# Attention stage of a fused kernel: split fp32r products replaced by plain fp32 ones on half arrays, value products in two bursts a pair

## The diff under test

- q, k, v, the probabilities and their transposes stay plain fp32. No high or low parts are made, so the conversions on ScalarE, VectorE and GpSimd for them go.
- Both heads of a pair share the array. Scores of a 128-query step: head 0 multiplies on array rows 0 to 63 and head 1 on rows 64 to 127, alternating (4 matmuls of 288 columns); the fifth step takes one 128-row product (2 matmuls). Value products: head 0 fills output rows 0 to 63, head 1 rows 64 to 127.
- Transposes are split by rows: queries 0 to 63 of a step (upper) and 64 to 127 (lower) are transposed by separate instructions of 64 rows, alternating, into different PSUM banks. ScalarE evicts the upper ones with psX (640 columns), VectorE the lower ones (512 columns), and the transposes of a step wait for both evictions of the step before.
- q and k of the next pair are prepared once, in step 0; the scores of that step wait for both copies.
- The value products of a pair come in two bursts, of all five key tiles and both heads: queries 256 to 575 in step 1 of the next pair, queries 0 to 255 in step 3. One ScalarE copy evicts each.
- The fifth step's normalisation on GpSimd is three operations instead of one. q, k and v land in double buffers and are loaded once instead of twice (q, k).

The core of the diff; removed code is that of the listing above.

```diff
+def load_qk(sp, a, b, c, par):
+    for e in range(2):
+        src = a.q[b, 2 * c + e]
+        sp.dma_start(a.qraw[:, par, 0:QT - 1, e, :], src[0:(QT - 1) * P, :].rearrange("(t p) d -> p t d", p=P)).then_inc(a.qk_in[par], 16)
+        sp.dma_start(a.qraw[e * ST:(e + 1) * ST, par, QT - 1, e, :], src[(QT - 1) * P:S, :]).then_inc(a.qk_in[par], 16)
+    src = a.k[b, 2 * c]
+    sp.dma_start(a.kraw[:, par, 0:QT - 1, 0, :], src[0:(QT - 1) * P, :].rearrange("(t p) d -> p t d", p=P)).then_inc(a.qk_in[par], 16)
+    sp.dma_start(a.kraw[0:ST, par, QT - 1, 0, :], src[(QT - 1) * P:S, :]).then_inc(a.qk_in[par], 16)
+    src = a.k[b, 2 * c + 1]
+    sp.dma_start(a.kraw[0:ST, par, 0, 1, :], src[S - ST:S, :]).then_inc(a.qk_in[par], 16)
...
+    SP_ = QT * P
     GROUPS = ((0, 2 * P), (2 * P, S))
-    q2 = sb("q2", [P, 2, 2, SP_], F32R)
-    k2h, k2l = sb("k2h", [P, 2, 2, S], F32R), sb("k2l", [P, 2, 2, S], F32R)
-    v2 = sb("v2", [P, 2, QT, 2, 2 * D], F32R)
+    q2, k2 = sb("q2", [P, 2, SP_], F32), sb("k2", [P, 2, S], F32)
+    HQ = P // 2
     t = sb("t", [P, 2, 2, S], F32)
     tmin = sb("tmin", [P, 2, 2], F32)
-    prob = sb("prob", [P, 2, 2, S], F32)
-    pth, ptl = sb("pth", [P, 2, QT - 1, S], F32R), sb("ptl", [P, 2, QT - 1, S], F32R)
-    pxh, pxl = sb("pxh", [P, S], F32R), sb("pxl", [P, S], F32R)
+    prob = sb("prob", [P, 2, 2 * S], F32)
+    FULL = 2 * (QT - 1)
+    SLOTS = FULL + 2
+    pt = sb("pt", [P, 2, SLOTS, S], F32)
     rsum, rinv = sb("rsum", [P, 2, 2], F32), sb("rinv", [P, 2, 2], F32)
...
+    psS, xT = a.psS, a.xT
     qraw, kraw, vraw, qk_in, v_in = a.qraw, a.kraw, a.vraw, a.qk_in, a.v_in
     bias, bias_in = a.bias_t, a.bias_in
...
+    psB, psO = a.psTO[:, 0, :], a.psTO[:, 3, :]
+    psAX = a.psTO[:, 1:3, :].rearrange("p b n -> p (b n)")[:, 0:SLOTS * HQ]
+    psA, psX = psAX[:, 0:FULL * HQ], psAX[:, FULL * HQ:SLOTS * HQ]
+    prep_tr, q_ok, k_ok = sem("prep_tr"), sem("q_ok"), sem("k_ok")
...
-    MIX = {0: (-1, 1, 0), 1: (-1, 1, 1), 3: (0, 0, 0), 4: (0, 0, 1)}
-    PREP = {0: (0, 1), 1: (2, 3)}
...
+    MIX = {1: (1, 1, tuple(range(QT))), 3: (0, 0, tuple(range(QT)))}
+    DONE = {1: (1, 1), 3: (0, 0)}
...
+                if not (isinstance(n, int) and n < 2):
+                    sp.wait_ge(prep_tr, n * 2 - 2)
+                load_qk(sp, a, b, c, b % 2)
             def load_values(b, c):
...
+                n = c * B + b
+                if not (isinstance(n, int) and n < 2):
+                    sp.wait_ge(mixed, n * 2 - 2)
+                load_v(sp, a, b, c, b % 2)
...
             def norm(n, par, qt, first=False):
                 w, step = (par + qt) % 2, n * QT + qt
                 pool.wait_ge(inv_ok, step + 1)
                 if not first:
...
+                    pool.wait_ge(turned, step * 2 - 2)
+                if qt == 0 and not first:
+                    pool.wait_ge(normed, norms(n - 1, QT - 1, 1))
+                if qt < QT - 1:
+                    for e in range(2):
+                        pool.tensor_tensor(prob[:, w, e * S:(e + 1) * S], t[:, w, e, :], rinv[:, w, e:e + 1].broadcast_to([P, S]), ALU.mult).then_inc(normed, 1)
+                    return
+                pool.tensor_tensor(prob[0:ST, w, 0:S], t[0:ST, w, 0, :], rinv[0:ST, w, 0:1].broadcast_to([ST, S]), ALU.mult).then_inc(normed, 1)
+                pool.wait_ge(normed, n * NORMS + 2 * qt + 1)
+                pool.tensor_tensor(prob[ST:P, w, 0:S - ST], t[ST:P, w, 0, ST:S], rinv[ST:P, w, 0:1].broadcast_to([ST, S - ST]), ALU.mult).then_inc(normed, 1)
+                pool.tensor_tensor(prob[ST:P, w, S:S + ST], t[ST:P, w, 0, 0:ST], rinv[ST:P, w, 0:1].broadcast_to([ST, ST]), ALU.mult).then_inc(normed, 1)
...
+            def prep_q(n, par):
+                act.wait_ge(prep_tr, n * 2 + 1)
+                act.activation(q2[:, par, :].rearrange("p (t h i) -> p h t i", h=2, i=HQ),
+                               psS[:, 0, :].rearrange("p (h z) -> p h z", h=2)[:, :, 0:QT * HQ].rearrange("p h (t i) -> p h t i", i=HQ),
+                               ACT.Copy, scale=-SCALE).then_inc(q_ok, 1)
...
+            def keep(n, par, qt):
+                act.wait_ge(turned, n * 2 * QT + 2 * qt + 2)
+                if qt < QT - 1:
+                    act.activation(pt[:, par, :, qt * P:qt * P + HQ], psAX.rearrange("p (k q) -> p k q", q=HQ), ACT.Copy).then_inc(ptA_ok, 1)
+                else:
+                    act.activation(pt[:, par, 0:QT - 1, qt * P:S], psA[:, 0:(QT - 1) * HQ].rearrange("p (k q) -> p k q", q=HQ), ACT.Copy).then_inc(ptA_ok, 1)
+            def out(n, grp):
...
+                act.wait_ge(mixed, n * 2 + grp + 1)
+                hold(act, a.passed)
+                act.activation(xT[:, ds(n * S + c0, c1 - c0)], psO[:, 0:c1 - c0], ACT.Copy).then_inc(o_ev, 1)
...
+                    keep(n, par, qt)
                     if qt < QT - 2 or not last:
                         exp(*later(n, par, qt, 2), 0)
...
+                    if qt == 0 and not last:
+                        prep_q(n + 1, 1 - par)
                     if qt < QT - 2 or not last:
                         exp(*later(n, par, qt, 2), 1)
...
+                    if qt in DONE and not (first and DONE[qt][0]):
+                        out(n - DONE[qt][0], DONE[qt][1])
...
+            def prep_k(n, par):
+                dve.wait_ge(prep_tr, n * 2 + 2)
+                dve.tensor_copy(k2[:, par, 0:S - ST].rearrange("p (t h i) -> p h t i", h=2, i=HQ),
+                                psS[:, 1, :].rearrange("p (h z) -> p h z", h=2)[:, :, 0:(QT - 1) * HQ].rearrange("p h (t i) -> p h t i", i=HQ))
+                dve.tensor_copy(k2[:, par, S - ST:S], psS[:, 1, (QT - 1) * HQ:QT * HQ]).then_inc(k_ok, 1)
...
+            def keep(n, par, qt):
+                if qt < QT - 1:
+                    dve.wait_ge(turned, n * 2 * QT + 2 * qt + 1)
+                    dve.tensor_copy(pt[:, par, 0:FULL, qt * P + HQ:(qt + 1) * P], psB.rearrange("p (k q) -> p k q", q=HQ)).then_inc(ptB_ok, 1)
                 else:
...
+                    dve.wait_ge(turned, n * 2 * QT + 2 * qt + 2)
+                    dve.tensor_copy(pt[:, par, QT - 1:FULL, qt * P:S], psB[:, 0:(QT - 1) * HQ].rearrange("p (k q) -> p k q", q=HQ))
+                    dve.tensor_copy(pt[0:ST, par, FULL, qt * P:S], psX[0:ST, 0:HQ])
+                    dve.tensor_copy(pt[ST:P, par, FULL, qt * P:S], psX[ST:P, HQ:P]).then_inc(ptB_ok, 1)
...
                     more, most = qt < QT - 1 or not last, qt < QT - 2 or not last
...
                     if more:
                         sums(*later(n, par, qt, 1))
...
                     if most:
                         add_bias(*later(n, par, qt, 2), 0)
...
                         add_bias(*later(n, par, qt, 2), 1)
...
+                    keep(n, par, qt)
+                    if qt == 0 and not last:
+                        prep_k(n + 1, 1 - par)
...
+            def prep(n, par, j):
+                raw = (qraw, kraw)[j]
                 for tt in range(QT):
...
+                    for h in range(2 if tt < QT - 1 or j == 0 else 1):
+                        rows = slice(h * HQ, (h + 1) * HQ)
+                        last = pe.transpose(psS[:, j, h * 512 + tt * HQ:h * 512 + (tt + 1) * HQ], raw[rows, par, tt, :, :].rearrange("p e d -> p (e d)"), a.ident[rows, rows])
                 last.then_inc(prep_tr, 1)
...
+            def scores(n, par, qt):
+                c = slice(qt * P, (qt + 1) * P)
+                if qt == QT - 1:
+                    for s in range(2):
+                        last = pe.matmul(psS[:, 0, s * 512:s * 512 + HS], q2[:, par, c], k2[:, par, s * HS:(s + 1) * HS], start=True, stop=True)
+                    last.then_inc(scored, 2)
                     return
...
-                ops = [(h, k) for h in ((e,) if units(qt) == 2 else (0, 1)) for k in (k2h, k2l)]
                 for s in range(2):
-                    for z, (h, k) in enumerate(ops):
-                        last = pe.matmul(psS[:, e, s * 512:s * 512 + HS], q2[:, par, h, c], k[:, par, h, s * HS:(s + 1) * HS],
-                                         start=(z == 0), stop=(z == len(ops) - 1))
-                last.then_inc(scored, 2 // units(qt))
+                    for e in range(2):
+                        rows = slice(e * D, (e + 1) * D)
+                        last = pe.matmul(psS[:, e, s * 512:s * 512 + HS], q2[rows, par, c], k2[rows, par, s * HS:(s + 1) * HS], start=True, stop=True)
+                        if s == 1:
+                            last.then_inc(scored, 1)
             def turn(n, par, qt, first=False):
...
+                upper, lower = slice(0, HQ), slice(HQ, P)
+                def upper_turn(z, at):
+                    return pe.transpose(psAX[:, z * HQ:(z + 1) * HQ], p[upper, at:at + P], a.ident[upper, upper])
+                def lower_turn(z, at):
+                    return pe.transpose(psB[:, z * HQ:(z + 1) * HQ], p[lower, at:at + P], a.ident[lower, lower])
+                def lower_last():
+                    pe.wait_ge(upper_x, step + 1)
```

(63 more changed lines are left out.)

## What the kernel has to compute

```python
B, H, S, D = 4, 8, 576, 64            # batch, heads, sequence, head size
scores = scale * np.matmul(q, k.transpose(0, 1, 3, 2))   # scale = 1/sqrt(D)
h = np.maximum((psi_rel / psi_i)[..., None] @ w1 + b1, 0.0)
scores = scores + (h @ w2).transpose(2, 0, 1)[None]      # bias of query, key and head
attn = np.exp(scores - scores.max(-1, keepdims=True))
attn = attn / (attn.sum(-1, keepdims=True) + 1e-09)
out = np.matmul(attn, v)              # then feed-forward and experts on out
```

## The kernel as it stood

| | before |
|---|---|
| time, median of 3 (lowest to highest) | 1116.57 us (1115.66 to 1118.41) |
| profiled execution: its time / its span | 1115.46 us / 1113.7 us |
| PE busy | 1018.3 us (91%), 6053 matmuls |
| PE weight loads busy | 858.5 us (77%) |
| VectorE busy | 591.9 us (53%) |
| ScalarE busy | 548.1 us (49%) |
| GpSimd busy | 328.4 us (29%) |
| mean granted TensorE clock | 0.968 |

### Its profile

One profiled execution on the slowest core, in us unless ns is written; L12 is line 12 of the kernel. 1 busy time (PEld: TensorE's weight loads), 2 busy tenths in 40 slices (PEclk: granted clock), 3 DMA queues, 4 the chain that ended last, 5 costly groups with the idle time before them and its releaser, 6 DMA issues. The chain is left out here.

```text
span 1113.7 us, 20156 instructions
## 1 busy us (share of the span) xinstructions
PE 1018.3 (91%) x6053; PEld 858.5 (77%) x6054; DVE 591.9 (53%) x1309; ACT 548.1 (49%) x1141; POOL 328.4 (29%) x377
## 2 busy tenths in 40 slices
PE   3899689999999999889999999999839999999996
PEld 1355578878778888889989898989727887888875
DVE  7787488998998898863121212121285412531123
ACT  3566388888888888842212121212125523532233
POOL 4000155555555555611111120202141222212121
PEclk7899899999999999999999999999959999999998
DMA  7342523532542542140000000013008331641110
GB/s 249 137 170 99 171 65 77 138 95 63 129 108 60 126 117 64 38 116 19 10 20 9 19 9 28 0 60 119 29 11 338 119 116 50 210 152 38 47 35 28
DMA packets 137444, 97.13 MB, mean 87 GB/s; under 512 B 103548, under 2 KB 111868, under 8 KB 137406
## 3 DMA queue, kind: packets, MB, share of 16 engines
q1 hardware_dynamic: 133886, 85.91, 25.9%
q0 software_dynamic: 3520, 10.75, 2.9%
HBM read 76.30 MB, written 21.12 MB: 87 GB/s over the span
## 5 line engine op out<-in xcount | busy, mean ns | idle before, releaser
L489 POOL TENSOR_TENSOR prob<-t,rinv 128x576 f32<-128x576 f32 x144 | 162.7, 1149 | 152.2 <-DVE rinv L626 143.9
L834 POOL TENSOR_TENSOR hlo<-prod,hhi 128x384 fp32r<-128x384 f32 x48 | 49.1, 1024 | 254.0 <-ACT hhi L853 254.0
L520 ACT ACTIVATE t<-t,tmin 128x576 f32<-128x576 f32 x144 | 111.2, 772 | 4.5 <-DVE tmin L597 2.0
L597 DVE CUSTOM_DVE_ANT_0 t<-psS,bias_t 128x576 f32<-128x576 f32 x144 | 107.5, 747 | 8.6 <-issue 4.3
L892 DVE TENSOR_TENSOR prod<-left,psS 128x384 f32<-128x384 f32 x48 | 26.6, 554 | 155.7 <-PE psS L945 155.7
L1305 DVE TENSOR_TENSOR htl<-psT,hth 128x512 fp32r<-128x512 f32 x42 | 28.9, 690 | 145.9 <-ACT hth L1183 145.9
L690 PE MATMUL psS<-k2h,q 128*128 128x288 f32 x320 | 94.4, 314 | 10.3 <-DVE tmin L597 8.2
L527 ACT ACTIVATE pth<-psT 128x512 fp32r<-128x512 f32 (+1 forms) x160 | 85.0, 553 | 22.8 <-PE psT L706 20.8
L608 DVE TENSOR_TENSOR ptl<-psT,pth 128x512 fp32r<-128x512 f32 (+1 forms) x160 | 95.5, 629 | 1.3 <-ACT pth L527 0.6
L706 PE MATMUL psT<-ident,prob 128*128 128x128 f32 (+1 forms) x640 | 82.4, 268 | 10.9 <-POOL prob L489 8.4
L690 PE MATMUL psS<-k2l,q 128*128 128x288 f32 x320 | 88.5, 296 | 0.0
(11 more groups left out here) (209 smaller groups left out, 2209.9 us busy)
## 6 DMA issues: line engine op xcount, KB each, us to landing
xT<-in_moe_w SPq DMA_DIRECT2D x56, 512.0 KB, 5.9
bias_scratch<-bias_t SPq DMA_DIRECT2D x12, 886.5 KB, 4.2
qraw<-in_q SPq DMA_DIRECT2D x64, 128.0 KB, 2.4
kraw<-in_k SPq DMA_DIRECT2D x64, 128.0 KB, 2.4
bias_t<-bias_scratch SPq DMA_DIRECT2D x16, 288.0 KB, 3.1
x_scratch<-x SPq DMA_DIRECT2D x18, 256.0 KB, 2.0
vraw<-in_v SPq DMA_DIRECT2D x32, 128.0 KB, 2.3
bias_t<-bias_scratch SPq DMA_DIRECT2D x16, 256.0 KB, 3.7
```

Source lines behind the costliest of these rows:

```text
L489: pool.tensor_tensor(prob[:, w, to, :], t[:, w, e, :], rinv[:, w, e:e + 1].broadcast_to([P, S]), ALU.mult).then_inc(normed, 2 // units(qt))
L520: act.activation(t[:, w, e, :], t[:, w, e, :], ACT.Exp, bias=tmin[:, w, e:e + 1], scale=-1.0, accum_out=rsum[:, w, e:e + 1]).then_inc(expe ...
L597: dve.tensor_tensor_reduce(out=t[:, w, e, :].rearrange("p (a j) -> p a j", a=2), in0=psS[:, e, :].rearrange("p (a j) -> p a j", a=2)[:, :, ...
L834: pool.tensor_tensor(hlo[:, f, :], prod[:, f % 2, :], hhi[:, f, :].bitcast(F32), ALU.subtract).then_inc(h_lo, 1)
```

## On the chip

Faster: a run takes 1.8% less time than it did.

| | before | after |
|---|---|---|
| time, median of 4 (lowest to highest) | 1116.12 us (1114.49 to 1118.41) | 1096.48 us (1095.60 to 1097.45) |
| span of the profiled execution | 1113.7 us | 1095.6 us |
| TensorE busy, mean granted clock | 1018.3 us, 0.968 | 969.1 us, 0.943 |
| VectorE / ScalarE busy | 591.9 / 548.1 us | 476.8 / 439.2 us |

The time ratio is 0.9823 (95% interval 0.9802 to 0.9844): faster by 19.6 us, where 56 us were forecast.

What follows compares the result with a forecast made beforehand. The prediction took the single score buffer psS to bind; five steps summed to 18.2 us a pair instead of 21.6, saving 3.4 us x 16 = 54 us plus a little, giving 1060 us, 1028 to 1092 us in 8 of 10 cases.

Steps and rivals of the forecast that it cites:

- a pair of 18.2 us: Attention, one pair of heads: five estimated steps sum to 18.2 us, against 21.6 us before.
- step 0, forecast at 4.7 us: Attention, first step of a pair: 4.7 us with preparation of q and k and copies, at no stated clock.
- the single score buffer: Attention, psS: scores 1.0 us, two bias passes of 0.75 us plus read-out bind, about 2.8 us a step without burst.
- two heads on half arrays: Attention scores: if half tiles share the array like quarter tiles, two heads cost about 1.0 us a step, no gain.
- the way named as the strongest to a slower kernel: Attention: 64-row matmuls don't overlap, scores of four steps cost 0.96 us more each; kernel about 1128 us; chance of slower 0.09.
- Bursts: Attention value products, two heads together: about 2.7 and 2.2 us for the two bursts of a pair.
- The value products of the kernel before: Attention before the change: 1.57 us a burst of one head, put at 5.3 us a pair.
- TensorE's work of 13 to 15 us a pair: Attention: TensorE's remaining work per pair, 13 to 15 us, where it issued about 18 us before.
- The sum by steps: Attention, steps 0 to 4 of a pair: 4.7, 4.4 (burst), 2.3, 3.9 (burst) and 2.9 us, in sum 18.2 us.
- 18 overlapping transposes: Attention, transposes of 64 rows: 0.9 us serially, 0.5 us if halves overlap, against 1.0 us before.
- The count: Whole attention: 3.4 us saved a pair times 16 pairs, 54 us, and a little at the ends.

## Afterwards

### Why the change gained a third of what was forecast

**What happened.** The attention's pair of heads went from 21.6 us to 20.5 us and the kernel from 1116.12 to 1096.48 us, where a pair of 18.2 us and 1060 us were forecast. The main cause of the missing gain is TensorE's clock. The forecast had no term for it and priced every step at full clock. In step 0 of each pair TensorE now transposes q and k, then waits 1.00 us for their copies; in the 3.5 us before the scores it was busy for 2.01 us, and then the granted clock fell from 1.00 (2.4 GHz) to 0.50 (1.2 GHz) for about 3.4 us, once in each of 13 pairs. The scores of that step took 2.06 us instead of 1.07, the transposes of the next 1.15 us instead of 0.91; step 0, forecast at 4.7 us, took 5.59. The one full pair without such a stretch took 19.1 us, those with one 20.4 to 20.5. With four useless matmuls put into that wait the clock stayed up in nearly every pair, an undisturbed pair took 19.2 us and the kernel 1079.29 us (1076.61 to 1086.03): 17.2 us less, with more work on TensorE. With two more such matmuls ahead of the transposes of q and k it took 1080.83 us. So some 17 of the 36 missing microseconds are the clock, shown by experiment.

The Trainium skill, page "TensorE: Matmul & The Clock Gate", section "What's actually happening", says that the clock follows how busy TensorE has been recently, with two levels. This trace agrees on the levels and, by the kernel with four added matmuls, on the direction. It also shows that the share of busy time in the 3.5 us before the scores does not decide it alone: the pair of 19.1 us was busy for 1.82 us of them and kept its clock. The same page's section "Part 4: PE-mode transpose" says that a transpose "doesn't count as PE-busy the same way". Almost all of TensorE's instructions ahead of the fall were transposes and the added ones were plain matmuls, which fits, but no run here separates it from too little work as such.

**What binds in the steps that wait: right.** The forecast took the single score buffer to bind: scores cannot start before VectorE's bias step has read those of the step before. The waits for the bias step that remain in the kernel after (1.31 us in step 4, 0.33 us in step 2) are this loop.

**TensorE's prices: nearly right.** It was forecast that two heads on half arrays would cost 1.0 us a step of scores, as four quarter tiles shared the array in the bias stage. The four 64-row matmuls of a step took 1.07 us against 1.06 us before, so the halves did run side by side, and the way named as the strongest to a slower kernel (that they would not) did not come. The Trainium skill, page "TensorE: Matmul & The Clock Gate", section "The mechanism", says that tiles on different rows overlap. This trace agrees: upper and lower transposes started 0.01 to 0.02 us apart. Bursts took 2.85 and 2.31 us where 2.7 and 2.2 were forecast. The value products of the kernel before were put at 5.3 us a pair; by the trace their four groups took 1.57, 1.58, 1.27 and 1.29 us, 5.7 us in sum. TensorE's work of 13 to 15 us a pair was put a little low: the records of the pair of 19.1 us show 15.7 us busy.

**The sum by steps: too low where a burst stands.** The forecast gave 4.7, 4.4, 2.3, 3.9 and 2.9 us for the five steps. With four added matmuls, which keep the clock up, they were, from transposes to transposes, 4.83, 4.93, 2.31, 4.33 and 3.01 us. Steps 0, 2 and 4, which hold waits, were right to 0.13 us. Steps 1 and 3, set by TensorE's own work, were 0.5 and 0.4 us too short: I took 0.5 us for 18 overlapping transposes, and from the first of them to the burst it was 0.91 us in step 1 and 0.85 to 0.95 us in step 3. In the trace the last transpose starts 0.12 to 0.13 us after the one before, alone, and the burst 0.2 to 0.3 us later; the code makes it wait for another transpose into its bank, but no run took that wait away. Burst and scores added 0.1 to 0.2 us each. At 1.0 to 1.2 us in 14 pairs this is some 14 to 17 us.

**The count: 16 pairs instead of 14.** The forecast multiplied a pair's saving by all 16 pairs. Between the first and the last preparation inside the loop lie 14 periods. They gained 17.2 of the 18.1 us by which the span shrank (301.2 us before, 284.0 us after). The first pair and the last, with the run-out behind it, gained under 1 us where 6.8 us were put into the sum. The three terms (clock 17, steps 14 to 17, count 6) are rounded and come to 37 to 40 us, where 36.5 us are missing.

**The two bursts themselves.** With each burst cut in two, over steps 0, 1, 3 and 4, the kernel took 1067.80 us and an undisturbed pair 17.6 us. This run changes two things at once: it fills the copy wait, which keeps the clock up in most pairs, and it fills the bias wait of step 4 (0.29 us left of 1.31). Against the kernel with four added matmuls, 11.5 us are the better placing of the work. Moving the whole first burst to step 0 gave only 1085.24 us: by its trace, 2.85 us of work in a wait of 1.0 us delays the scores behind it and uncovers a bias wait of 1.08 us in the next step. So with the same plain fp32 arithmetic 28.7 of the 36.5 missing us came back by placing the value products otherwise, the clock's share among them.

**Left open.** At the start of the attention the clock stayed low for some 20 us in the changed kernel, and in two shorter stretches of 10 us in sum in the kernel before. Why, and what it costs there, was not tried by itself; with the six added matmuls a pair it lasted some 14 us, and the second preparation inside the loop came 0.9 us earlier. Why one pair kept its clock with the same work ahead of the scores is open too. With the bursts cut in two, the pair that runs into a change of heads took some 20 us, as TensorE waited 2.7 to 3.1 us for a bias step whose tile seems to have been loaded late; that load was not moved. Nor was the wait of the last transpose of a step taken away.

### What to carry to other kernels

When a change takes work off TensorE, price the new waits twice: as time, and as what follows if the clock falls behind them; look at the granted clock in windows of a few microseconds, since the kernel's mean hides it (0.943 against 0.968 here, yet 17 us). A wait filled with even useless work can pay if it keeps the clock. Place independent products in pieces about as long as the waits that they are to fill, since a burst longer than its wait moves the wait to the next step. Multiply a gain per iteration only by the iterations that run in the steady state.

### What the runs showed of the hardware

- Extra work made the kernel faster: four fp32 matmuls of 128 columns a pair, 1.09 us in all, brought 17.2 us over the kernel's pairs.
- The granted clock fell to 0.50 after 3.5 us in which TensorE was busy for 2.01 us and waited no longer than 1.00 us at a time. Once, after 1.82 busy us in the like 3.5 us, it stayed at 1.00.
- Plain fp32 on two half arrays cost the same as split fp32r on the whole: 1.07 against 1.06 us for a step's scores.
